# A fold of two weight matrices, from full fp32 products to three fp32r products on split operands

**Profiler page.** One profiled execution on the slowest core, in us unless ns is written; L12 is line 12 of the kernel. 1 busy time (PEld: TensorE's weight loads), 2 busy tenths in 40 slices (PEclk: granted clock), 3 DMA queues, 4 the chain that ended last, 5 costly groups with the idle time before them and its releaser, 6 DMA issues.

```text
span 847.3 us, 29618 instructions
## 1 busy us (share of the span) xinstructions
PE 811.7 (96%) x11996; PEld 671.2 (79%) x11997; DVE 480.9 (57%) x909; ACT 341.0 (40%) x631; POOL 317.3 (37%) x365
## 2 busy tenths in 40 slices
PE   7899989999999999999999999999899999999995
PEld 2565657888778877887788789898799899998994
DVE  2787866665876587667767631558353334533331
ACT  1555554544654464456545532342422124221220
POOL 6466544444445444544453000920222223222221
PEclk9999999999999999999999999999999999999998
DMA  8535312110231122111211120143611110111111
GB/s 269 158 110 146 91 42 66 44 44 22 64 117 45 25 62 80 44 43 44 81 34 34 23 64 13 46 160 125 258 48 38 47 37 29 46 37 46 37 38 32
DMA packets 55914, 59.12 MB, mean 70 GB/s; under 512 B 28408, under 2 KB 48136, under 8 KB 54896
## 3 DMA queue, kind: packets, MB, share of 16 engines
q1 hardware_dynamic: 52272, 46.92, 19.0%
q0 software_dynamic: 3520, 10.44, 4.0%
HBM read 42.37 MB, written 10.63 MB: 63 GB/s over the span
## 4 chain that ended last, share of the span: by engine, by line
PE 84%; DVE 5%; ACT 4%; issue 3%; DMA 2%; POOL 1%; SPq 1%; ACTq 0%; DVEq 0%; POOLq 0%
PE banks L1661 23%; PE banks L1824 13%; PE banks L1840 13%; PE banks L1679 11%; PE banks L1624 3%; PE banks L1857 3%; PE banks L1463 3%; PE banks L1508 2%; PE banks L1604 2%; PE banks L1581 2%; PE banks L1592 1%; DVE corr L1016 1%; DMA woT<-in_w_outT 1%; PE banks L1724 1%; DVE picked L1009 1%
## 5 line engine op out<-in xcount | busy, mean ns | idle before, releaser
L1661 PE MATMUL banks<-xr,w12r 128*128 128x512 f32 x864 | 217.0, 401 | 0.9 <-DVE xr L1085 0.9
L1661 PEld LDWEIGHTS banks<-xr,w12r 128*128 128x128 f32 x864 | 157.9, 189 | 36.7 <-issue 1.7
L1824 PE MATMUL banks<-experts,xsr 128*128 (+1 forms) x486 | 120.2, 400 | 1.2 <-DVE xsr L1247 1.2
L1840 PE MATMUL banks<-experts,hTr 128*128 (+1 forms) x624 | 116.1, 341 | 1.5 <-DVE hTr L1349 1.5
L1679 PE MATMUL banks<-kept,hr 128*128 128x392 f32 x576 | 111.5, 346 | 0.0
L1840 PEld LDWEIGHTS banks<-experts,hTr 128*128 128x128 f32 x624 | 108.4, 188 | 1.8 <-issue 1.7
L625 POOL TENSOR_TENSOR nm<-am,planes_sb 128x256 f16<-128x256 f32 x48 | 37.8, 787 | 192.3 <-DVE xfin L1038 185.2
L1824 PEld LDWEIGHTS banks<-experts,xsr 128*128 128x128 f32 x486 | 89.2, 188 | 20.9 <-DVE xsr L1247 1.4
L1679 PEld LDWEIGHTS banks<-kept,hr 128*128 128x128 f32 x576 | 100.9, 188 | 2.2
L749 ACT ACTIVATE inv<-banks 128x512 f16<-128x512 f32 x96 | 57.2, 596 | 80.2 <-PE banks L1508 46.8
L1016 DVE STREAM_TRANSPOSE corr<-picked 128x512 f16<-128x512 f16 x96 | 68.3, 712 | 3.3
(11 more groups left out here) (184 smaller groups left out, 1274.1 us busy)
## 6 DMA issues: line engine op xcount, KB each, us to landing
raw<-in_moe_w SPq DMA_DIRECT2D x6, 1536.0 KB, 9.1
kq<-in_qT SPq DMA_DIRECT2D x24, 256.0 KB, 2.7
kept_rows<-rows SPq DMA_DIRECT2D x7, 770.0 KB, 4.6
vals<-in_v SPq DMA_DIRECT2D x25, 192.0 KB, 2.9
kraw<-in_k SPq DMA_DIRECT2D x24, 192.0 KB, 2.5
w3T<-in_w3T SPq DMA_DIRECT2D x8, 512.0 KB, 4.7
w<-in_w SPq DMA_DIRECT2D x8, 384.0 KB, 3.6
xT<-yT SPq DMA_DIRECT2D x96, 32.0 KB, 1.9
```

The source lines that it names most:

```text
L1661: last = mm(psum[:, UP + w, :], w12r[:, p, w, k, j * P:(j + 1) * P], xr[:, r, k, :], start=(k == 0 and p == r), stop=(k == KT - 1 and p == 1))
L1824: last = mm(psum[:, f, :], xsr[:, w, p, k, :], experts[:, bass.ds(slot * (2 * WE) + at, FF // 2)], start=(k == 0 and p == r), stop=(k == K ...
L1840: last = mm(psum[:, 4 + w, 0:DM], hTr[:, p, k, :], experts[:, bass.ds(slot * (2 * WE) + at, DM)], start=(k == 0 and p == r), stop=(k == FT ...
```

**Timings so far.**

| | before |
|---|---|
| time, median of 3 | 849.62 us |
| the profiled execution's own time | 849.18 us |
| its span in the profile | 847.3 us |
| TensorE (PE) busy | 811.7 us, 96% |
| PE weight loads (PEld) | 671.2 us, 79% |
| VectorE (DVE) busy | 480.9 us, 57% |
| ScalarE (ACT) busy | 341.0 us, 40% |
| GpSimd (POOL) busy | 317.3 us, 37% |
| PE's share of the chain that ended last | 84% |

**Computes.**

```python
for t in range(S):                       # attention, per batch and head
    y[:, :, t] = einsum('bhd,bhde->bhe', q[:, :, t], state)
    v_old = einsum('bhde,bhd->bhe', state, k_n[:, :, t])
    state = state + beta[:, :, t] * einsum('bhd,bhe->bhde', k_n[:, :, t], v[:, :, t] - v_old)
h = ((x @ w1) * (x @ w2)) @ w3           # bilinear layer: 384 -> 1024 -> 1024
x = h @ w_out                            # 1024 -> 384
logits = x @ w_gate + modality_bias[modality_id]
e = argmax(logits)                       # experts: x[e] @ w1[e], relu, @ w2[e], times the gate's weight
```

**Patch.** Both operands of the fold are split into an fp32r upper part (ScalarE copy) and an fp32r lower part (VectorE, operand less upper part), and each product becomes three: upper by upper, upper by lower, lower by upper. The output weights are split in eight rows of 128x384, two a slot, in turn 0; w3 in sixteen half blocks of 128x512, two slots ahead of their use. Raw w3 has two buffers instead of three. The gate's columns are split in the same way.

```diff
+        wo_raw = sbuf(unsplit, "wo_raw", [P, FT, DM])       # shares its place with kept
-        wo_x = sbuf(prep, "wo_x", [P, FT, WX])
-        w3T = sbuf(prep, "w3T", [P, W_SLOTS, FT, P])
+        wo_r = sbuf(prep, "wo_r", [P, 2, FT, WX], F32R)      # shares its place with woT
+        w3r = sbuf(prep, "w3r", [P, 2, 2, FT // 2, P], F32R)
+        w3T = sbuf(prep, "w3T", [P, FT, P])
...
+        def halves_split(u, at):
+            ahead = [n // (FT // 2) for d in ((2,) if fold_place(u, at) > -2 else (2, 1, 0))
+                     for n in folds_of(u, at + d) if n % (FT // 2) == 0]
+            return sorted(ahead)
+        def rows_split(u, at):
+            n = 2 * (fold_place(u, at) + 3)
+            return range(n, n + 2) if 0 <= n < FT else range(0)
...
+            def split_rows(k):                               # ScalarE
+                act.wait_ge(q["w_out_in"], 16)
+                act.wait_ge(q["wgo_done"], 2)
+                nc.scalar.activation(wo_r[:, 0, k, 0:DM], wo_raw[:, k], ACT.Copy).then_inc(q["wo_upper"], 1)
+            def split_w3(n):
+                i, h = n // 2, n % 2
+                act.wait_ge(q["w3_in"], 16 * (i + 1))
+                since(act, q["w34_done" if h else "w3_half"], i)
+                nc.scalar.activation(w3r[:, h, 0], raw_w3(i)[:, h * FT // 2:(h + 1) * FT // 2], ACT.Copy
+                                     ).then_inc(q["w3_upper"], 1)
...
+            def split_rows(k):                               # VectorE
+                dve.wait_ge(q["wo_upper"], k + 1)
+                nc.vector.tensor_tensor(wo_r[:, 1, k, 0:DM], wo_raw[:, k], wo_r[:, 0, k, 0:DM], ALU.subtract
+                                        ).then_inc(q["wo_lower"], 1)
+            def split_w3(n):
+                i, h = n // 2, n % 2
+                dve.wait_ge(q["w3_upper"], n + 1)
+                nc.vector.tensor_tensor(w3r[:, h, 1], raw_w3(i)[:, h * FT // 2:(h + 1) * FT // 2], w3r[:, h, 0],
+                                        ALU.subtract).then_inc(q["w3_lower"], 1)
...
             def dense(u, at):                                # ScalarE and VectorE alike
+                for k in rows_split(u, at):
+                    split_rows(k)
+                for n in halves_split(u, at):
+                    split_w3(n)
                 for i in folds_ended(u, at):
                     take_fold(i)
...
             def fold(i, k):                                  # TensorE
-                last = mm(psum[:, UP + i % 2, 0:WX], w3T[:, i % W_SLOTS, k, :], wo_x[:, k, :],
-                          start=(k == 0), stop=(k == FT - 1))
+                if i == 0:
+                    pe.wait_ge(q["wo_lower"], k + 1)
+                if at == 0:
+                    pe.wait_ge(q["w3_lower"], 2 * i + h + 1)
+                for p, r in parts:                           # ((0, 0), (0, 1), (1, 0))
+                    last = mm(psum[:, UP + i % 2, 0:WX], w3r[:, h, p, at, :], wo_r[:, r, k, :],
+                              start=(k == 0 and p == r), stop=(k == FT - 1 and p == 1))
```

More of the change, by code:

```diff
@@ L34 @@
 W_SLOTS = 3
+RAW_SLOTS = 2
 SPLITS = 6
@@ L138, in program @@
         small = sbuf(top, "small_sb", [P, M_STARTS])
+        unsplit = ExitStack()
+        wo_raw = sbuf(unsplit, "wo_raw", [P, FT, DM])
+        unsplit.close()
         folded = ExitStack()
@@ L169, in program @@
         prep = ExitStack()
-        wo_x = sbuf(prep, "wo_x", [P, FT, WX])
-        woT = sbuf(prep, "woT", [P, KT, FF])
-        w3T = sbuf(prep, "w3T", [P, W_SLOTS, FT, P])
+        turned = ExitStack()
+        woT = sbuf(turned, "woT", [P, KT, FF])
+        turned.close()
+        wo_r = sbuf(prep, "wo_r", [P, 2, FT, WX], F32R)
+        w3r = sbuf(prep, "w3r", [P, 2, 2, FT // 2, P], F32R)
+        w3T = sbuf(prep, "w3T", [P, FT, P])
         wg = sbuf(prep, "wg", [P, KT, E])
@@ L245, in plane64, with raw_w3 @@
             return planes64[:, k:k + 1, :].to_broadcast([P, n, R])
-        names = """const_in wprep_in w_out_in w3_in w12_in wgo_done wgo_rows wgo_turned wgo_taken w34_done w34_upper w34_taken
+        def raw_w3(i):
+            return w3T[:] if i % RAW_SLOTS == 0 else rows[:].rearrange("p b n -> p (b n)")[:, 0:FT * P].rearrange(
+                "p (k n) -> p k n", k=FT)
+        names = """w3_upper w3_lower w3_half wo_upper wo_lower gate_upper const_in wprep_in w_out_in w3_in w12_in wgo_done wgo_rows wgo_turned wgo_taken w34_done w34_upper w34_taken
             key_pad_clear state_clear squared summed rooted root_added
@@ L372, in folds_ended, with fold_place @@
             return [n // FT for n in folds_of(u, at) if n % FT == FT - 1]
+        def fold_place(u, at):
+            return SPLITS * (u - 1) + at + FOLD_LEAD
+        def halves_split(u, at):
[5 more added lines that the diff above has]
+            return range(n, n + 2) if 0 <= n < FT else range(0)
         def fold_turn(i):
@@ L478, in load_w3 @@
                 since(sp, q["w3_in"], 16 * i)
-                since(sp, q["w34_done"], i - W_SLOTS + 1)
-                sp.dma_start(w3T[:, i % W_SLOTS], a["w3T"][:, :, i * P:(i + 1) * P]).then_inc(q["w3_in"], 16)
+                since(sp, q["w3_lower"], 2 * (i - RAW_SLOTS + 1))
+                sp.dma_start(raw_w3(i), a["w3T"][:, :, i * P:(i + 1) * P]).then_inc(q["w3_in"], 16)
             def load_w12(j):
@@ L495, in turn @@
                     load_v(u)
-                for n in range(W_SLOTS, FT):
-                    if u == fold_turn(n - W_SLOTS):
+                for n in range(RAW_SLOTS, FT):
+                    if u == fold_turn(n - RAW_SLOTS):
                         load_w3(n)
@@ L532, in _ @@
             load_v(0)
-            sp.dma_start(wo_x[:, :, 0:DM], a["w_out"]).then_inc(q["w_out_in"], 16)
+            sp.dma_start(wo_raw[:], a["w_out"]).then_inc(q["w_out_in"], 16)
             for n in range(W_SLOTS):
-                load_w3(n)
+                if n < RAW_SLOTS:
+                    load_w3(n)
                 load_w12(n)
@@ L852, in take_tokens, with take_gate @@
                                      ACT.Copy).then_inc(q["xs_upper"], 1)
+            def split_rows(k):
[8 more added lines that the diff above has]
+                                     ).then_inc(q["w3_upper"], 1)
+            def take_gate():
+                act.wait_ge(q["wgo_turned"], 1)
+                nc.scalar.activation(wo_r[:, 0, :, DM:], psum[:, UP, 0:FT * E].rearrange("p (k e) -> p k e", k=FT),
+                                     ACT.Copy).then_inc(q["gate_upper"], 1)
             def take_fold(i):
@@ L866, in dense @@
                     take_gate_rows(at // 2)
+                if u == 0 and at == 3:
+                    take_gate()
+                for k in rows_split(u, at):
+                    split_rows(k)
+                for n in halves_split(u, at):
+                    split_w3(n)
                 for i in folds_ended(u, at):
@@ L1097, in lower_h @@
                                         ).then_inc(q["h_ready"], 1)
+            def split_rows(k):
[7 more added lines that the diff above has]
+                                        ALU.subtract).then_inc(q["w3_lower"], 1)
             def take_gate():
[L1100 to L1103, removed]
+                dve.wait_ge(q["gate_upper"], 1)
+                nc.vector.tensor_tensor(wo_r[:, 1, :, DM:], psum[:, UP, 0:FT * E].rearrange("p (k e) -> p k e", k=FT),
+                                        wo_r[:, 0, :, DM:], ALU.subtract).then_inc(q["wgo_taken"], 1)
             def take_fold(i):
@@ L1619, in fold @@
             def fold(i, k):
+                h, at = k // (FT // 2), k % (FT // 2)
                 if k == 0:
                     pe.wait_ge(q["wgo_taken"], 1)
-                    pe.wait_ge(q["w3_in"], 16 * (i + 1))
                     since(pe, q["w34_taken"], i - 1)
-                last = mm(psum[:, UP + i % 2, 0:WX], w3T[:, i % W_SLOTS, k, :], wo_x[:, k, :],
-                          start=(k == 0), stop=(k == FT - 1))
-                if k == FT - 1:
-                    last.then_inc(q["w34_done"], 1)
+                if i == 0:
[5 more added lines that the diff above has]
+                              start=(k == 0 and p == r), stop=(k == FT - 1 and p == 1))
+                if at == FT // 2 - 1:
+                    last.then_inc(q["w34_done" if h else "w3_half"], 1)
             def logit_columns(products):
```

**Predicted.** The prediction took attention steps on ScalarE, VectorE and GpSimd to bound 18 to 47 us, mostly TensorE 54 to 108 us. 4.5 us lost early and some 2 us won later gave 852.3 us, between 843.5 and 859.

**After the run.** Slower: a run takes 2.5% more time than it did.

The kernel takes 872.41 us (median of 4 runs, 870.33 to 873.20), against 850.62 us before: 1.0252 times as long, 95% interval 1.0237 to 1.0267. That is 21.8 us slower; 852.3 us had been forecast. The profiled execution took 872.01 us, its span is 870.3 us.

What follows compares the result with a forecast made beforehand.

Steps and rivals of the forecast that it cites:

- the fold's saving: On TensorE, each product of the fold saves 0.13 us as three fp32r products, some 8 us over all 64.
- the later stages: Work behind the first 118 us: untouched by the change, carrying the shift through to the end.
- the early splits: Turn 0: some 6 us of splits each on VectorE and ScalarE, partly hidden in gaps; 4 to 5 us of delay.
- a good half of TensorE's saving: Turns 1 to 5: share of 1.6 us a turn lost to VectorE's order of work; net gain 1 to 4 us.
- The price of a single split: A split of 128x512 costs 0.67 us on VectorE and 0.63 us on ScalarE; one of 128x384 three quarters.
- The price of the products: Fold on TensorE: 0.71 us for a product before, 0.58 us for the three fp32r products replacing it.
- TensorE's large share of the chain: From 54 to 108 us the chain of waits lies mostly on TensorE, with the fold as its largest part.

**Why the prediction was wrong.**

The measured outcome, 21.8 us slower, has three parts, and the gain that was set against them did not arrive. The largest part had been forecast; what failed is that late loads were not in the sum, that the fold's saving was taken to reach the end, and that the later stages were taken to be untouched.

**The main cause is the splitting, about 11 us, and the prediction had its total nearly right.** With raw w3 loaded in time (the next point), leaving out fourteen of the sixteen splits of w3 and six of the eight of the output weights took the kernel from 866.13 to 854.91 us; left out one group at a time, they gave 6.6 and 2.5 us. The prediction set 4.5 us against the early splits and let the others eat "a good half of TensorE's saving", about 6 of 8 us in its sum: 10.5 us, with VectorE as the one to pay. The price of a single split was too low: all of them took VectorE 19.3 us instead of 15, and in the stretch from 28 to 36 us, where one of 128x512 took 1.75 us and not 0.67, TensorE was busy for 3.52 us at a granted clock of 0.50, its lower level of 1.2 GHz; before it was busy for 7.33 us of the same stretch, at 0.79. In turns 1 to 5 the splits stand between steps of the attention that follow one another, so that they lengthen the chain and don't fill gaps.

**Late raw w3 is about 6 us, and was not in the sum at all.** With two raw buffers instead of three each block is loaded a block later, and the splits want it two slots earlier. The load stands in one queue behind transfers of x and two loads of w1 and w2 that each wait for the one before. ScalarE stood still three times, 10.9 us in all, with the attention's evictions behind it. Loading all of raw w3 about a turn ahead, four of its blocks into places of their own, brought 872.4 to 866.3 us. The diff showed both the lost buffer and the earlier use; the prediction checked neither against SyncE's queue.

**The saving of some 8 us did not reach the end.** The price of the products was right: three take 0.58 us for 0.71 us, and with most splits left out the fold's busy time fell by 7.5 us, from 50.4 to 42.9 us. But turns 1 to 5 became only 1.2 us shorter. The step that failed is reading TensorE's large share of the chain as the bound of a turn. With the shorter fold its part of the chain in these turns fell by 5.4 us, GpSimd's rose by 3.4 us and that of TensorE's other matmuls by 1.1 us: beside the fold lies the attention's own chain over VectorE, ScalarE and GpSimd, and it takes over. Stops of TensorE for which the profile shows no wait also came onto the chain, 3.5 us of them against 0.8 us before. With the splits in place the attention's chain is longer still: in the two kernels with raw w3 in time and all splits, 52 of 99 and 63 of 97 us of turns 1 to 5 on the chain are VectorE and GpSimd steps, splits included, against 32 of 89 before.

**"The later stages are untouched and carry the shift through" failed by 4.4 us.** The lag behind the kernel before grows from 18.2 to 22.6 us between 340 and 556 us. Two stops of TensorE, for which the profile shows no wait and which the kernel before doesn't have, stand where it grows, at 444 and 487 us, 1.7 us in all; the rest stays open. The kernel before with nothing but a longer warm-up, which moves TensorE's instructions by about as many places as the change does, took 852.38 us (2.2 us slower), with two such stops at other times.

Put together: 6 us by late loads (872.4 to 866.1), 11 us by splits (866.1 to 854.9), and 4.7 us that remain over the kernel before when both are gone, about what the late stretch loses. The pieces come from runs with their own scatter, 1 to 3 us for most and 6 us for the kernel at 866.1, and the remainder still has two rows and two halves of splitting in it. Of the 20 us between the forecast and the measured time, the late loads are 6, the saving that did not arrive about 7 and the late stretch 4. (The forecast's own sum, 849.6 + 4.5 - 2, gives 852.1 us; 852.3 was written.)

**What to carry to other kernels.**

An engine's share of the chain says who is last, not by how much: before shortening it, measure the next chain under it, here one turn's steps over VectorE and GpSimd. Work that is moved from a matrix engine to engines that also carry a serial chain is added to that chain in program order, at the durations of the place where it stands. When a buffer is given up or data is wanted earlier, follow the load back through its queue, with every wait that stands ahead of it.

**What the runs showed of the hardware.**

The same VectorE split varied threefold: the instructions of 128x384 with two inputs in SBUF took 0.51 us at the least and 1.51 us at the most (ns, least, median and most):

```profile
L1151 DVE TENSOR_TENSOR wo_r<-wo_raw,wo_r x8: 510/706/1509, 25.3 to 36.3; 128x384 fp32r<-128x384 f32 x8
```

The four of them that ran while GpSimd had no instruction took 0.51 to 0.56 us, the four beside GpSimd's instructions 0.86 to 1.51 us. Of 128x512, those without GpSimd took 0.65 to 0.69 us and those beside it 0.65 to 1.75 us, so not every GpSimd instruction slows them. In the stretch of the slow ones GpSimd was busy for 6.19 of 8 us, and VectorE never idle (28 to 36 us; first before, then after):

```profile
28.00:36.00 8.00, 7.33 (x122) 4.39 (x123) 5.05 (x11) 2.30 (x6) 7.57 (x9) 0.79 0.72 207
...
28.00:36.00 8.00, 3.52 (x54) 2.84 (x54) 8.00 (x10) 3.04 (x8) 6.19 (x6) 0.50 0.44 125
```

The Trainium skill, "SBUF — State Buffer", section "Who interferes with whom", states that a VectorE instruction with two SBUF inputs contends with a GpSimd instruction that reads SBUF. The spread beside a busy GpSimd agrees, and no run here took GpSimd's work away to show it alone.

TensorE's price depends on what came before it: the first products of the fold took 2.26 us for six, 0.38 us each, after TensorE had been idle for most of 28 to 32 us (busy 0.64 of 4 us), at a granted clock that stood at 0.50 from 28 to 39 us:

```profile
36.67 2.26 PE banks L1693 x6
```

In the kernel with raw w3 in time twelve took 2.33 us, 0.19 us each, in turn 2, at a granted clock of 1.00:

```profile
65.78 2.33 PE banks L1704 x12
```

Not expected was the third thing: a warm-up with 144 more instructions on TensorE in the first 11 us made the kernel 2.2 us slower, and the loss shows more than 200 us later. TensorE's stops of 0.59 to 1.55 us for which the profile shows no wait, 40 in nine traces, all fell on record 193 or 194 of a group of 256 in its stream, and most groups show none. Which matmul stands there, and whether it is on the chain, changes with what stands ahead of it in the stream; what TensorE waits for at that place, no run here shows.
